# Putting the second expert's loads behind the scatters, and its splitting into the last three blocks of the first slot

## The edit

Three things are done. (1) On SyncE's queue the wait for all scatters stands ahead of the second expert's first chunk, the rows of slot 1 are loaded behind that chunk, and `gi` behind the fourth. (2) In slot 0 alone ScalarE and VectorE split no piece in blocks 2 to 4, and two pieces each in blocks 5, 6 and 7; pieces 6 and 7 stay after the slot's last product. (3) In slot 0 the split of `mT` moves from block 1 to block 6, and ScalarE waits for `m0_zero` there; the two waits ahead of the slot are gone. The later slots are as they were.

```diff
+def next_pieces(t, f):
+
+    if isinstance(t, int) and t == 0:
+        return range(2 * (f - 5), 2 * (f - 4)) if f >= 5 else ()
+    return range(f - 2, f - 1) if f >= 2 else ()
+
+
+def first_tokens_at(t):
+
+    return KF - 2 if isinstance(t, int) and t == 0 else 1
...
         e = expert_of(1)
+        sp.wait_ge(zero_out, 16 * SUB)
+        sp.wait_ge(scattered, 16 * NT)
         for c in range(CHUNKS):
             load_piece(e, c, (c + 1) * KF // CHUNKS)
-        sp.wait_ge(zero_out, 16 * SUB)
-        sp.wait_ge(scattered, 16 * NT)
+            if c == 0:
+                load_x(1, KD)
         sp.dma_start(gi[:], xs_dram[0:NTOK, DM:ROW].rearrange("(i p) r -> p i r", p=P)).then_inc(gi_landed, 16)
-        load_x(1, KD)
...
-                if f == 1:
+                if f == first_tokens_at(t):
+                    if isinstance(t, int):
+                        act.wait_ge(m0_zero, 1)
                     need(act, mT_act, t * 2)
                     need(act, mT_dve, t)
                     act.copy(m_hi[:], mT[:, :, 0:GRP]).then_inc(m0h_done, 1)
-                if f >= 2:
-                    split_w(t + 1, f - 2)
+                for n in next_pieces(t, f):
+                    split_w(t + 1, n)
...
-        act.wait_ge(m0_zero, 1)
         slot(0)
...
-                if f == 1:
+                if f == first_tokens_at(t):
                     dve.wait_ge(m0h_done, t + 1)
                     low(m_lo[:], mT[:, :, 0:GRP], m_hi[:]).then_inc(m0l_done, 1)
-                if f >= 2:
-                    split_w(t + 1, f - 2)
+                for n in next_pieces(t, f):
+                    split_w(t + 1, n)
...
-        dve.wait_ge(m0_zero, 1)
         slot(0)
```

## The program it belongs to

```python
for t in range(S):                                   # attention, per batch and head
    state = f[:, :, t, :, None] * state + einsum('bhd,bhde', k[:, :, t], v[:, :, t])
    y[:, :, t] = einsum('bhd,bhde->bhe', q[:, :, t], state)
...
expert_idx = np.argmax(logits, axis=1)               # experts: N=3072 tokens, D=384, E=8, F=1024
for e in range(E):
    mask = expert_idx == e
    h = np.maximum(x[mask] @ w1[e], 0.0)
    out[mask] = gate_w[mask, None] * (h @ w2[e])
...
a = x @ w1; b = x @ w2                               # gated layers
h = a * b @ w3
out = h @ w_out
```

## The kernel as it stood

| what | value |
|---|---|
| median of three runs | 761.31 us (760.79 to 761.64) |
| the profiled execution, its own time | 764.95 us |
| span of that execution, first to last instruction | 763.2 us |
| mean granted TensorE clock | 0.985 |
| TensorE busy with matmuls | 724.4 us |
| VectorE, ScalarE, GpSimd busy | 322.9, 281.6, 212.5 us |

### Profiler output for the unedited kernel

One profiled execution on the slowest core, in us unless ns is written; L12 is line 12 of the kernel. 1 busy time (PEld: TensorE's weight loads), 2 busy tenths in 40 slices (PEclk: granted clock), 3 DMA queues, 4 the chain that ended last, 5 costly groups with the idle time before them and its releaser, 6 DMA issues.

```text
span 763.2 us, 13668 instructions
## 1 busy us (share of the span) xinstructions
PE 724.4 (95%) x4832; PEld 646.6 (85%) x4832; DVE 322.9 (42%) x528; ACT 281.6 (37%) x520; POOL 212.5 (28%) x246
## 2 busy tenths in 40 slices
PE   4999999999479999999999989999999999999995
PEld 3999999856279999999999988898988988889885
DVE  5667777557135564564554651211211212112110
ACT  6666666423034354453453542302213022121220
POOL 7656756317700000000000002305224042141341
PEclk9999999999779999999999999999999999999998
DMA  8677885264824453552553451001000000000001
GB/s 252 183 230 212 267 231 136 75 187 152 283 54 125 124 166 96 152 165 82 159 153 100 132 146 55 1 1 41 1 17 24 0 31 10 4 38 0 21 21 41
DMA packets 78542, 79.51 MB, mean 104 GB/s; under 512 B 20688, under 2 KB 66776, under 8 KB 78512
## 3 DMA queue, kind: packets, MB, share of 16 engines
q1 hardware_dynamic: 75184, 68.88, 30.6%
q0 software_dynamic: 3328, 10.25, 3.7%
HBM read 64.09 MB, written 15.02 MB: 104 GB/s over the span
## 4 chain that ended last, share of the span: by engine, by line
PE 68%; issue 15%; POOL 11%; another core or an unknown queue 3%; ACT 1%; DVE 0%; POOLq 0%; DVEq 0%
PE bank L760 9%; PE bank L762 9%; PE bank L761 9%; POOL p_lo L583 7%; PE b_a L760 6%; PE b_a L761 6%; PE b_a L762 6%; PE b_a L620 4%; PE bank L629 3%; PE bank L660 3%; POOL out L588 3%; PE b_a L730 3%; PE bank L669 3%; PE bank L649 3%
## 5 line engine op out<-in xcount | busy, mean ns | idle before, releaser
L583 POOL TENSOR_TENSOR p_lo<-prod,p_hi 128x512 fp32r<-128x512 f32 x48 | 61.5, 1286 | 441.5 <-ACT p_hi L1003 441.5
L1000 ACT COPY a_sb<-b_a 128x512 f32<-128x512 f32 x48 | 28.3, 589 | 222.9 <-PE bank L762 222.9
L1335 DVE TENSOR_TENSOR prod<-bank,a_sb 128x512 f32<-128x512 f32 x48 | 33.2, 692 | 163.9 <-ACT a_sb L1000 163.9
L760 PE MATMUL b_a<-x_hi,w_hi 128*128 128x432 f32 x192 | 69.7, 363 | 15.3 <-DVE w_lo L1230 15.3
L965 ACT ACTIVATE h_hi<-b_a 128x432 fp32r<-128x432 f32 x64 | 34.1, 532 | 120.4 <-PE b_a L762 120.4
L1299 DVE SCALAR_TENSOR_TENSOR h_lo<-b_a,h_hi 128x432 fp32r<-128x432 f32 x64 | 38.9, 607 | 89.6 <-ACT h_hi L965 89.6
L1230 DVE TENSOR_TENSOR w_lo<-w_raw,w_hi 128x768 fp32r<-128x768 f32 x72 | 67.8, 957 | 6.6
L760 PE MATMUL bank<-h_hi,w_hi 128*128 128x432 f32 x192 | 70.1, 365 | 0.0
L761 PE MATMUL b_a<-x_lo,w_hi 128*128 128x432 f32 x192 | 69.5, 362 | 0.0
L762 PE MATMUL b_a<-x_hi,w_lo 128*128 128x432 f32 x192 | 69.4, 361 | 0.0
L762 PE MATMUL bank<-h_hi,w_lo 128*128 128x432 f32 x192 | 68.7, 358 | 0.0
(11 more groups left out here) (199 smaller groups left out, 1433.2 us busy)
## 6 DMA issues: line engine op xcount, KB each, us to landing
w_raw<-sets SPq DMA_DIRECT2D x80, 192.0 KB
w_raw<-sets SPq DMA_DIRECT2D x40, 384.0 KB
ring_all<-qkvf SPq DMA_DIRECT2D x24, 384.0 KB, 4.1
xs<-x_sorted SPq DMA_DIRECT2D x9, 772.0 KB, 6.0
ring_f<-qkvf SPq DMA_DIRECT2D x24, 192.0 KB, 4.0
ring_all<-qkvf SPq DMA_DIRECT2D x24, 192.0 KB, 3.2
x_recurrence<-x_all SPq DMA_DIRECT2D x24, 192.0 KB, 3.6
w_sb<-w_t SPq DMA_DIRECT2D x8, 512.0 KB, 4.9
```

The source lines that it names most:

```text
L583: pool.tensor_tensor(p_lo[:, f, :], prod[:, f % 2, :], p_hi[:, f, :].bitcast(F32), ALU.subtract).then_inc(pl_done, 1)
L760: pe.matmul(acc, a_hi, b_hi, start=first, stop=False, skip_group_check=skip)
L1000: act.copy(a_sb[:, f % 2, :], b_a[f % 2][:]).then_inc(as_done, 1)
L1335: dve.tensor_tensor(prod[:, f % 2, :], b_b[f % 2][:], a_sb[:, f % 2, :], ALU.mult).then_inc(pr_done, 1)
```

## Forecast, written ahead of the run

Bound taken: TensorE's 15.3 us idle time ahead of slot 0, from late signals with the wait for the zeros hidden behind. 764.95 - 16.0 + 1.0 = 750.0 profiled, 746.3 or 750.0 timed; 748.5 taken, range 744 to 760.5.

## Measured

Change in run time: -1.5%.

The changed kernel takes 749.32 us (median of four executions, 748.14 to 751.13), the kernel before 761.35 us beside it; the ratio is 0.9845, with a 95% interval of 0.9826 to 0.9864. The profiled execution took 749.98 us, of which 748.2 are its span. In the changed kernel `h_hi` has line 978, `w_hi` of a piece 954, `w34` high 963 and low 1244, `m_hi` 984, the matmuls 773 to 775, `w34` matmuls 743.

What follows compares the result with a forecast made beforehand.

Steps and rivals of the forecast that it cites:

- the sum: Likeliest case (chance 0.70, range 744.5 to 752): 764.95 - 16.0 + 1.0 = 750.0 us for a profiled execution.
- crowding: Doubled splits on VectorE delay TensorE at slot 1's start (0.3 us) and first block (0.8): about 1.0 us lost, bounds 0 and 2.
- The hold begins with the loads: Before slot 0: TensorE's late signals start with the second expert's loads at 185.79, so deferring those loads should free them.
- hold: Before slot 0: ScalarE sees TensorE's `w34_done` signals 18.6 and 14 us after the products end.
- the second reading: Only the profiled execution has the hold; timed runs wait for the zeros (761.8 before), and the changed kernel takes 750.0.
- 16.0 us on the start of `second_layer(0)`: Slot 0: `second_layer(0)` starts at 203.68, not 219.69; 14.0 us from the earlier start, 2.0 from the clock.
- The clock: Slot 0's first 18 matmuls run at full clock after 1.3 us of idleness: 3.53 us, not 5.52.
- The zeros cost nothing: Slot 0: zeros of `mT` done at 213.4 or earlier, wanted by block 6 at about 221.9; cost nothing.
- The loads are just in time: Slot 0: late chunks and slot 1's rows land before they are wanted, chunk 2 by 0.4 us; cost 0, bounds 0 and 2.
- The scatters alone hold the signals: Rival, chance 0.13: slot 0 stays held until the scatters land, moving loads frees nothing; 760.6 to 762.3, about 761.3 us.
- The hold goes with the loads: Rival, chance 0.08: the load burst holds signals over slot 0's blocks 3 to 7; 763 to 776, about 770 us.
- Loads that land much later: Rival, chance 0.09: slot 0's late chunks arrive well after they are wanted; 752 to 759.8 us.

Runs made afterwards that it cites:

- e1: Changed kernel with part 1 undone: the second expert's loads stand again ahead of the wait for the scatters; 750.60 us, ratio 0.9849.
- e2: Kernel before with part 1 alone: loads behind the scatters, waits for the zeros and splits as before; 761.78 us, ratio 0.9999.
- e6: Kernel before with part 3 alone: only the wait for the zeros and the split of `mT` moved, to block 4; 749.40 us, ratio 0.9839.
- e5: Kernel before, unchanged, profiled once more; 761.45 us, ratio 0.9999, the profiled execution 760.93.
- e8: Changed kernel, unaltered, run again for more executions on the same chip; 750.78 us.
- e4: Changed kernel with the split of `mT` in slot 0 moved from block 6 to block 4; 750.01 us.
- e9: Part 3 alone on the kernel before, with the loops over slots 8 to 14 inside one test for more than eight slots; 747.11 us, ratio 0.9809.
- e3: Changed kernel with part 2 undone: slot 0's pieces split one by one in blocks 2 to 7, loads still late; 756.08 us, ratio 0.9926.

## Looking back

### Why the prediction was right, and where its reasons were not

- **The number and the side.** 748.5 was forecast, 749.32 measured, inside the likeliest case's own range. The profiled execution took 749.98, and the sum said 750.0. That agreement is luck in part: with measured terms the sum is 764.95 - 16.9 + 0.4 + 1.7 = 750.1. A front part that happened to be 0.9 us shorter and a crowding 0.6 smaller than forecast made up for a 1.7 us fall of the clock that the sum did not have. The 748.5 stood between two readings of which only one held.
- **"The hold begins with the loads"**, and with it the idea that deferring them frees TensorE: wrong. e1 has the loads early and no hold; e2 has them late and no gain. All of the gain is part 3's (e6); parts 1 and 2 are not needed. The profiled execution of before was the odd one out. What I wrote as the second reading, timed runs that wait for the zeros, was right: e5 and e2 show the wait (13.66 and 13.5 us), the 761.8 worked out for it met 761.35, and no time or mean clock of the other executions speaks against it. What caused the hold stays open: it was seen once and did not come again. It was not of TensorE's signals alone, for SyncE was late in it too: it issued the second chunk of slot 1's expert 3.87 us behind the first (189.66 and 185.79), where e5 and e1 took 2.17 and 2.16, though VectorE's splits of expert 0 ran as in e1.
- **16.0 us on the start of `second_layer(0)`**: 219.69 to 202.77 is 16.9, of which 0.9 is a shorter front part of this execution (the transposes stand at 186.18 and not at 187.07). Against a profile without the hold, e5, it is less. From the start of `w34(6)` to `second_layer(0)` are 212.68 - 186.73 = 25.95 us there and 202.77 - 187.49 = 15.28 here: 10.7 us. The clock comes on top: at 0.51, the 18 matmuls of e5's last stretch take 6.32 us of busy time where the earlier trace rows had 3.53, so that costs some 2.8 us more. (The prediction took 2.0 for it.) With the later fall of the clock against it (1.7, below) and the crowding (0.4) that makes 10.7 + 2.8 - 1.7 - 0.4 = 11.4 us. The two profiled executions are 760.93 - 749.98 = 10.95 apart, and 11.7 from the start of `w34(6)` on, since e5's front part was 0.76 us shorter.
- **The clock**: right for slot 0 (3.63 us for 18 matmuls). In e5 the clock is at 0.51 from 212 to 219, after 10.5 us of idleness. The Trainium skill (TensorE: Matmul & The Clock Gate, What's actually happening) says that the slow level is the default and that activity lifts it, and this trace agrees. A term was missing: the fall from 439 to 442.4, seen in all five profiles of the kernels with the gain and the loops (the changed kernel, e8, e1, e4, e6) and, by the mean clock, in 18 of their 23 executions. At half speed 3.4 us cost 1.7. This is where the 749.3 instead of 748 comes from: executions at a mean clock of 0.997 took 747.6 to 748.9 us, those at 0.992 to 0.995 took 749.4 to 751.4.
- **The zeros cost nothing**: right; they were ready at 212.06 and wanted at 221.0.
- **The loads are just in time**: nearly. ScalarE waited 0.25 and 0.34 us where nothing was forecast, and TensorE lost nothing by it. From SyncE's first issue chunk 1 took 11.9 us and chunk 2 14.2, where 10.6 and 13.4 were worked out; the first issue came 0.8 us sooner than in the profile of before, as the front part was shorter. The Trainium skill (DMA: Bandwidth & Descriptors, Rules for kernel authors) advises to issue a DMA early and to wait for it late. Following it costs nothing here (e1 and e6), and e4 and e6 show its side: with late loads the time that the moved `m_hi` frees becomes a wait of 2.02 us, with early ones not.
- **Crowding**: 1.0 us forecast, 0.38 measured: right in kind, too large in size. Both of its terms were too large, the 0.3 us at slot 1's start and the 0.8 us in its first block. VectorE's rows at the slot's end:

```profile
226.45 1.81 DVE L1244 TENSOR_TENSOR w_lo<-w_raw,w_hi 128x768 fp32r<-128x768 f32 x2
228.19 1.63 DVE L1244 TENSOR_TENSOR x_lo<-bank,x_hi 128x432 fp32r<-128x432 f32 x3
```

```profile
228.84 0.47 PE L773 MATMUL b_a<-x_hi,w_hi 128*128 128x432 f32 x1
```

`x_lo` starts at 228.19 and slot 1 at 228.84, 29.70 us behind slot 0's start. Slot 2 starts at 258.79 and slot 3 at 288.42, in the same timeline: 29.63 us for an undisturbed slot. So 0.07 are lost at slot 1's start, and 0.32 inside it (228.84 to 258.79 are 29.95). One reason is that VectorE was ahead of the reckoning: `x_lo` ended at 229.82, 9.2 us behind block 6's result (220.59), and 9.7 were worked out.
- **The rivals.** The scatters alone hold the signals: no, they run in every kernel here, and only one profile has the hold; that moving the loads frees nothing, which stood under that rival, did come true (e2). The hold goes with the loads: no, no hold lies under the late loads of the changed kernel. Loads that land much later: no, the waits were 0.25 and 0.34 us.

### What to carry to other kernels

One profiled execution can hold a stall that the timed ones don't have: when it lies well above the median (here 3.6 us) and a wait ends in "remote", work out what the kernel would wait for without it, and look again before a cause is named. A wait that guards one use belongs at that use: moving the wait for the zeros from the slot's head to its block 4 was worth 12 us here, and deferring 3 MB of loads nothing. When a stall goes, look at the next short idle time of TensorE, for the clock may make it dearer: here seven empty loop trips cost 1.6 us net, and up to 1.7 more through the clock (749.40 us with them in e6, 747.11 in e9).

### What was not expected of the hardware

- In one execution ScalarE took up TensorE's results up to 18.6 us after the matmuls that made them, while matmuls went on at their usual pace. Whether the signals were late or ScalarE did not act on them, the trace does not tell. 49 others of the same kernel have mean clocks and times that leave no room for it.
- Whether a 2.36 us idle time is followed by a fall of the clock differs from execution to execution: two of eight executions of the changed kernel have a mean clock of 0.997, the others 0.992 to 0.994. The profiled ones were at the lower mean and show the fall; that every lower mean is this fall is inferred. The length of the idle time does not decide it: it is 2.36 to 2.42 us in the five profiles with a fall there, and 2.41 or 2.42 in the four without one (the kernel before, e2, e3, e5). Those four all have a stall and a fall in slot 0; whether that matters was not tried.
- Three of GpSimd's scatters are stretched, from 0.96 to 1.42 - 1.50 us, in the changed kernel as well, where no load runs beside them:

```profile
184.96 1.42 POOL L567 DMA_INDIRECT x_sorted<-x_all,pos  x1 [0.31 <-issue]
...
187.95 1.50 POOL L567 DMA_INDIRECT x_sorted<-x_all,pos  x1 [0.30 <-issue]
189.76 1.43 POOL L567 DMA_INDIRECT x_sorted<-x_all,pos  x1 [0.30 <-issue]
191.49 0.96 POOL L567 DMA_INDIRECT x_sorted<-x_all,pos  x1 [0.30 <-issue]
```

```profile
182.86 3.55 DVE L1244 TENSOR_TENSOR w_lo<-w_raw,w_hi 128x768 fp32r<-128x768 f32 x4
...
186.80 3.55 DVE L1244 TENSOR_TENSOR w_lo<-w_raw,w_hi 128x768 fp32r<-128x768 f32 x4
```

The stretched ones lie wholly or mostly within VectorE's subtractions of 128x768 (3.55 us for four), and the loads make no difference: the twenty scatters span 25.67 us here and 25.72 in the earlier trace rows, so the 1.7 us that I hoped to gain from them by moving the loads were not there. An earlier scatter takes 3.55 us (from 169.34 on) and lies mostly beside a VectorE instruction of 128x3072 (3.35 us from 168.71 on). But a scatter at 186.69 runs mostly beside the same subtractions and takes 0.96. That VectorE causes the stretch was not tried.
